# Scan and two MLPs on one core: keys and states of items 0 and 1 move behind the first up product, weight slices from period 6

### Which function is being tuned?

```python
def _attn_ref(q, k, v, alpha):              # 4 batches, 8 heads, 768 tokens, head size 48
    state = zeros((B, H, D, D))
    for t in range(S):
        state = alpha[:, :, t, :, None] * state + einsum('bhd,bhe->bhde', k[:, :, t], v[:, :, t])
        y[:, :, t] = einsum('bhd,bhde->bhe', q[:, :, t], state)

def _moe_ref(x, w_in, w_out):               # x 3072 x 384, w_in 384 x 2048, w_out 2048 x 384
    h = x @ w_in
    return (h * (1.0 / (1.0 + exp(-1.702 * h)))) @ w_out

def _moe2_ref(x, w_in, w_out):
    h = x @ w_in
    return (h - tanh(h)) @ w_out

# y, with the heads joined to 384 columns, goes through _moe_ref, and its result through _moe2_ref
```

### What was edited?

Ahead of up product 0, TensorE no longer transposes the keys of items 0 and 1 nor makes their products into the state. This is now done in `first_states`, which takes the place of the visit of item 2 behind up product 0, with a keys buffer and a PSUM place of its own for each item; ScalarE copies the keys of items 0, 1 and 2 behind the first GELU. The unread products become 6 and 20 in place of 5 and 10 (each is two instructions), and the 20 stand right behind the outputs of item 1. ScalarE still converts slices 0 to 3 ahead of period 0; slices 4 to 15, which came behind GELUs 0 to 3 and 7 to 14, now come behind GELUs 6 to 17, one pair behind each. On VectorE, the key and decay steps ahead of items 2 and 3 come before the state copies of items 0 and 1.

```diff
@@ -225,23 +225,25 @@
         F16 = sb("f16", [PX, SL, 8], where=att)
         S = sb("state", [PX, 2, SL, D], where=att)
         AT0 = sb("scores", [P, 4, C], where=att)
-        KT = sb("keysT", [P, 4, D], where=att)
+        KT0 = sb("keysT", [P, 4, D], where=att)
         MASK = sb("mask", [P, MASKW], I32, where=att)
         IDN = sb("ident", [PX, D], where=att)
         att.close()
 
         SG = [sb(f"sg{n}", [P, TB]) for n in U2]
+        KT = [KT0[:]] + [O[:, m, 0:4 * D].rearrange("p (k e) -> p k e", k=4) for m in (1, 2)]
         AT = [AT0[:], O[:, 0, 0:4 * C].rearrange("p (k t) -> p k t", k=4)]
 
         pX = [pb(f"pX{n}", [P, 4, 256]) for n in U2]
         pZ = [pb(f"pZ{n}", [P, 4, 256]) for n in U2]
         pS1 = [x[:, :, 0:S1W] for x in pX]
-        pP = [x[0:PX, :, S1W:S1W + D] for x in pX]
+        pP = pX[0][0:PX, :, S1W:S1W + D]
+        pP0 = [pZ[1][0:PX, :, (n + 1) * D:(n + 2) * D] for n in U2]
         pS4 = [z[:, :, 0:NW] for z in pZ]
         pS16 = [z[:, :, NW:2 * NW] for z in pZ]
         pY = [z[0:PX, :, 0:C] for z in pZ]
-        pKT = [z[:, :, C:C + D] for z in pZ]
-        pKT0 = [x[:, :, S1W + D:S1W + 2 * D] for x in pX]
+        pKT = pZ[0][:, :, C:C + D]
+        pKT0 = [pZ[1][:, :, 0:D], pZ[1][:, :, 0:D], pKT]
         H0, O0 = (pX[1][:, n:n + 2, :].rearrange("p k x -> p (k x)") for n in (0, 2))
         O1, O2 = (pZ[1][:, n:n + 2, :].rearrange("p k x -> p (k x)") for n in (0, 2))
         pO = [O0, O1, O2]
@@ -250,6 +252,10 @@
         def buf(j):
 
             return int(j == 1)
+
+        def keys_buf(j):
+
+            return j if j <= LEAD else 0
 
         def pH(N):
             return H0 if N < L1B * NF or N % 2 == 0 else H1
@@ -282,7 +288,7 @@
         o_copied, o_stored, out_stored = sem("o_copied"), sem("o_stored"), sem("out_stored")
         block = ctx.enter_context(nc.Block())
 
-        ZEROED = 5
+        ZEROED = 4
         Q_STEPS, Q_R1, Q_AL, Q_R4, Q_R16 = 10, 4, 5, 9, 10
         T_STEPS, T_AL, T_SF1, T_PF4, T_T16, T_SF16 = 12, 4, 3, 7, 8, 11
         PUTS = 9
@@ -623,13 +629,14 @@
             def state_products(j):
                 U, pp = item_of(j)[:2]
                 u = U % 2
-                pe.wait_ge(kt_copied, keys_before(j) + 1)
+                pe.wait_ge(kt_copied, max(2, keys_before(j) + 1))
                 if pp == 0:
                     pe.wait_ge(v_loaded[u], (U // 2 + 1) * 64)
+                out = pP0[j] if j < LEAD else pP
                 for q in range(2):
                     for z, h in TILES:
-                        last = nc.tensor.matmul(pP[buf(j)][head_rows(h), 2 * z + q, :],
-                                                KT[z * C:(z + 1) * C, 2 * (h ^ z) + q, :],
+                        last = nc.tensor.matmul(out[head_rows(h), 2 * z + q, :],
+                                                KT[keys_buf(j)][z * C:(z + 1) * C, 2 * (h ^ z) + q, :],
                                                 V[u][z * C:(z + 1) * C, h, 2 * pp + q, :], start=True, stop=True)
                 return last
 
@@ -662,15 +669,27 @@
                 pe.wait_ge(scores_ready, j)
                 pe.wait_ge(state_step, states_before(j))
                 last = scores_1(j)
-                if j == LEAD:
-                    pe.wait_ge(y_copied, j)
-                    keys_t(j, pKT[0]).then_inc(kt0_done, 1)
                 if made(j):
                     last = state_products(j)
                 last.then_inc(x_done, 1)
                 pe.wait_ge(y_copied, j)
                 scores_4_16(j)
 
+            def first_states():
+
+                pe.wait_ge(consts_loaded, 32)
+                pe.wait_ge(y_copied, LEAD)
+                keys_t(0, pKT0[0]).then_inc(kt0_done, 1)
+                scores_1(2)
+                pe.wait_ge(kt_copied, 1)
+                for j in (1, 2):
+                    keys_t(j, pKT0[j]).then_inc(kt0_done, 1)
+                for j in range(LEAD):
+                    state_products(j).then_inc(p_done, 1)
+                pe.wait_ge(kt_copied, 3)
+                scores_4_16(2)
+                state_products(2).then_inc(x_done, 1)
+
             def item_outputs(j):
 
                 U, pp, bb, ch = item_of(j)
@@ -678,7 +697,7 @@
                 pe.wait_ge(scores_ready, j + 1)
                 keys = LEAD < j + 1 < ITEMS and made(j + 1)
                 if keys:
-                    last = keys_t(j + 1, pKT[0])
+                    last = keys_t(j + 1, pKT)
                 if pp == 0:
                     pe.wait_ge(v_loaded[u], (U // 2 + 1) * 64)
                 if ch:
@@ -792,8 +811,10 @@
                         "p (k t) -> p k t", k=2), start=True, stop=True)
 
             def visit(j):
-                if j > LEAD:
-                    item_outputs(j - 1)
+                if j == LEAD:
+                    first_states()
+                    return
+                item_outputs(j - 1)
                 if j < ITEMS:
                     item_scores(j)
 
@@ -803,16 +824,10 @@
                 scores_4_16(j)
             item_outputs(0)
             pe.wait_ge(w_loaded[0][0], 16)
-            warm_up(pX[0], 5)
+            warm_up(pX[0], 6)
             item_outputs(1)
-            pe.wait_ge(consts_loaded, 32)
-            for j in range(LEAD):
-                keys_t(j, pKT0[j]).then_inc(kt0_done, 1)
-            for j in range(LEAD):
-                state_products(j).then_inc(p_done, 1)
             pe.wait_ge(y_copied, 1)
-            warm_up(pZ[0], 10)
-            pe.wait_ge(state_step, LEAD)
+            warm_up(pZ[0], 20)
             for kind, N in PRODUCTS:
                 if kind == "up":
                     up(N)
@@ -830,14 +845,14 @@
                 act.wait_ge(q_step, U * Q_STEPS + 1)
                 nc.scalar.activation(R4[U % 2][:, :, 0:SLOT], R1[U % 2][:, :, 0:SLOT], ACT.Copy).then_inc(q4_copied, 1)
 
-            def copy_keys(src):
-                nc.scalar.activation(KT[:], src, ACT.Copy).then_inc(kt_copied, 1)
+            def copy_keys(src, dst):
+                nc.scalar.activation(dst, src, ACT.Copy).then_inc(kt_copied, 1)
 
             def copy_outputs(j):
                 U, pp = item_of(j)[:2]
                 act.wait_ge(y_done, j + 1)
                 if LEAD < j + 1 < ITEMS and made(j + 1):
-                    copy_keys(pKT[0])
+                    copy_keys(pKT, KT[0])
                 if pp == 0 and U >= 2:
                     act.wait_ge(y_stored[U % 2], 64 * (U // 2))
                 nc.scalar.activation(Y[U % 2][:, :, 2 * pp:2 * pp + 2, :], pY[buf(j)].rearrange("d (z q) t -> d z q t", z=2),
@@ -884,20 +899,12 @@
             copy_outputs(1)
             act.wait_ge(y_copied, 2)
             store_y(act, 0, (1,))
-            for j in range(LEAD):
-                act.wait_ge(kt0_done, j + 1)
-                act.wait_ge(p_done, j)
-                copy_keys(pKT0[j])
             for F in range(4):
                 two_slices(F)
             queries_at = {VISIT_OF[j + 1] - 1: j // 2 + 1 for j in range(LEAD, ITEMS - 2, 2)}
             for N in range(ALLB * NF):
                 T, f = divmod(N, NF)
-                if VISITS.get(N) == LEAD:
-                    act.wait_ge(kt0_done, LEAD + 1)
-                    act.wait_ge(p_done, LEAD)
-                    copy_keys(pKT[0])
-                elif N in VISITS:
+                if N in VISITS and VISITS[N] > LEAD:
                     copy_outputs(VISITS[N] - 1)
                 act.wait_ge(h_done, N + 1)
                 if freed_by(N):
@@ -906,15 +913,17 @@
                     nc.scalar.activation(g_raw(N), H0[:, 0:width(T)], ACT.Gelu_apprx_sigmoid).then_inc(g_done, 1)
                 else:
                     nc.scalar.activation(SG[N % 2][:], pH(N), ACT.Tanh).then_inc(sg_done, 1)
+                if VISITS.get(N) == LEAD:
+                    for j in range(LEAD + 1):
+                        act.wait_ge(kt0_done, j + 1)
+                        copy_keys(pKT0[j], KT[keys_buf(j)])
                 if T >= PLAIN:
                     act.wait_ge(g_done, N + 1)
                     nc.scalar.activation(GH[:, columns(N)], g_raw(N), ACT.Copy).then_inc(gh_done, 1)
                 if N in queries_at:
                     plain_queries(queries_at[N])
-                if N < 4:
-                    two_slices(4 + N)
-                elif 7 <= N < NF - 1:
-                    two_slices(N + 1)
+                if 6 <= N < NF + 2:
+                    two_slices(N - 2)
                 for M in range(NF - 1, N, NF):
                     if BEHIND[M] == N:
                         act.wait_ge(o_done, M + 1)
@@ -1016,10 +1025,10 @@
                 if not made(j):
                     return
                 if j < LEAD:
-                    dve.wait_ge(p_done, j + 1)
+                    dve.wait_ge(p_done, LEAD)
                 if ch == 0:
                     nc.vector.tensor_copy(S[:, 1, :, :].rearrange("p (z s) e -> p z s e", z=2)[:, :, 2 * pp:2 * pp + 2, :],
```

(11 more changed lines are left out.)

### What does the profiler show before the change?

One profiled execution on the slowest core, in us unless ns is written; L12 is line 12 of the kernel. 1 busy time (PEld: TensorE's weight loads), 2 busy tenths in 40 slices (PEclk: granted clock), 3 DMA queues, 4 the chain that ended last, 5 costly groups with the idle time before them and its releaser, 6 DMA issues.

```text
span 977.2 us, 22232 instructions
## 1 busy us (share of the span) xinstructions
PE 952.2 (97%) x9342; PEld 823.7 (84%) x9342; DVE 544.2 (56%) x1349; ACT 334.1 (34%) x683; POOL 282.5 (29%) x314
## 2 busy tenths in 40 slices
PE   4799999999999999999999999999999999999998
PEld 3799999999999988888888888888888888888886
DVE  7679998878888877776321224334334333343333
ACT  2342333332332332323234554333333333333332
POOL 2554656555665655444001542000000000000000
PEclk9699999999999999999999999999999999999999
DMA  7833242332332432321113322020020010200000
GB/s 159 251 76 73 57 101 55 88 76 55 95 75 55 111 65 56 102 46 23 15 62 122 98 81 89 1 65 1 1 66 1 5 60 1 65 1 1 33 1 33
DMA packets 136533, 59.07 MB, mean 60 GB/s; under 512 B 114288, under 2 KB 131824, under 8 KB 136432
## 3 DMA queue, kind: packets, MB, share of 16 engines
q1 hardware_dynamic: 133616, 55.54, 22.6%
q10 hardware_dynamic: 2816, 2.10, 0.7%
HBM read 43.45 MB, written 14.16 MB: 59 GB/s over the span
## 4 chain that ended last, share of the span: by engine, by line
PE 94%; DVE 3%; DMA 1%; SPq 1%; issue 1%; ACT 0%; DVEq 0%; ACTq 0%
PE pX L741 38%; PE pZ L765 27%; PE pX L765 14%; PE pX L618 3%; PE pX L736 2%; PE pZ L700 2%; PE pZ L645 2%; PE pZ L604 2%; PE pZ L655 1%; PE pX L631 1%; PE pZ L691 1%; DVE scores L1056 1%; DMA w_raw<-w_out 1%; DVE w_lo L1062 1%; SPq L317 0%
## 5 line engine op out<-in xcount | busy, mean ns | idle before, releaser
L741 PE MATMUL pX<-x_hi,w_hi 128*128 128x512 f32 (+2 forms) x624 | 227.7, 365 | 0.7 <-ACT g L906 0.7
L741 PE MATMUL pX<-x_lo,w_hi 128*128 128x512 f32 (+2 forms) x624 | 227.3, 364 | 0.0
L741 PE MATMUL pX<-x_hi,w_lo 128*128 128x512 f32 (+2 forms) x624 | 227.3, 364 | 0.0
L1072 DVE TENSOR_TENSOR g_lo<-g,g_hi 128x512 fp32r<-128x512 f32 (+2 forms) x208 | 133.3, 641 | 155.0 <-ACT g_hi L911 154.8
L1171 DVE TENSOR_TENSOR g<-pX,sg 128x512 f32<-128x512 f32 x96 | 66.3, 691 | 177.7 <-ACT sg L908 177.7
L765 PE MATMUL pZ<-g_hi,w_hi 128*128 128x512 f32 (+2 forms) x414 | 151.0, 365 | 0.0
L765 PE MATMUL pZ<-g_lo,w_hi 128*128 128x512 f32 (+2 forms) x414 | 150.8, 364 | 0.0
L765 PE MATMUL pZ<-g_hi,w_lo 128*128 128x512 f32 (+2 forms) x414 | 150.8, 364 | 0.0
L911 ACT ACTIVATE g_hi<-g 128x512 fp32r<-128x512 f32 (+2 forms) x208 | 121.3, 583 | 78.0 <-DVE g L1171 74.5
L906 ACT ACTIVATE g<-pX 128x512 f32<-128x512 f32 (+3 forms) x144 | 65.6, 456 | 210.1 <-PE pX L741 175.9
L741 PEld LDWEIGHTS pX<-x_hi,w_hi 128*128 128x128 f32 x624 | 117.5, 188 | 17.8 <-ACT g L906 1.1
(11 more groups left out here) (95 smaller groups left out, 1136.9 us busy)
## 6 DMA issues: line engine op xcount, KB each, us to landing
v<-v_l SPq DMA_DIRECT2D x96, 48.0 KB, 2.6
x_raw<-hidden SPq DMA_DIRECT2D x6, 768.0 KB, 5.8
attn_out<-y SPq DMA_DIRECT2D x94, 48.0 KB, 1.8
out_t<-o SPq DMA_DIRECT2D x10, 384.0 KB, 3.4
alpha<-a_t SPq DMA_DIRECT2D x24, 128.0 KB, 3.0
r<-q_t SPq DMA_DIRECT2D x24, 128.0 KB, 3.0
k<-k_t SPq DMA_DIRECT2D x24, 128.0 KB, 3.0
w_raw<-w_in SPq DMA_DIRECT2D x16, 192.0 KB, 2.4
```

The source lines that it names most:

```text
L741: last = nc.tensor.matmul(pH(N)[:, 0:w], win(wp, f, m), XS[T % 2][xp][:, m, 0:w], start=(n == 0), stop=(n == len(terms) - 1))
L1072: nc.vector.tensor_tensor(GL[:, columns(N)], g_raw(N), GH[:, columns(N)].bitcast(F32), ALU.subtract).then_inc(gl_done, 1)
```

### How long did it take before?

| | |
|---|---|
| time, median of 3 runs | 978.44 us (977.95 to 981.07) |
| the profiled execution's own time | 978.98 us |
| its span | 977.2 us |
| TensorE matmul busy | 952.2 us (97%) |
| VectorE busy | 544.2 us (56%) |
| ScalarE busy | 334.1 us (34%) |
| GpSimd busy | 282.5 us (29%) |

### Faster or slower?

The edit hardly moved the run time (-0.25%).

In 20 runs each, taken in turn, the changed kernel has a median of 976.41 us (974.42 to 978.42) and the kernel before 979.2 us (977.85 to 983.08). The ratio is 0.9975, with a 95% interval of 0.9968 to 0.9982: 0.25% faster, where 0.74% was forecast (971.2 of 978.4 us). The profiled execution took 975.90 us, with a span of 974.1 us.

The account below looks back on a forecast made before the run. TensorE, busy for 97% of the span, was taken to bound the kernel, with other things setting the pace before about 47 us. Gain 6.9 + 0.7 - 0.4 = 7.2 us: 978.4 to 971.2 us, range 968.8 to 974.5 us.

Parts of the forecast that it names:

- 6.9 us on the end of TensorE's wait for the conversion of slice 4: Up products 1 to 3 run straight on, so the visit of item 3 starts at 35.4, not 42.31 us.
- The clock term: Fuller clock over the visit of item 3 and four periods after: up to 1.44 us, half counted, 0.7 us gained.
- 0.4 us for queries and weights needed sooner than they land: Loss of 0.4 us set against the gain, for item 4's queries and weight loads now needed before they land.
- All of it ahead of a stretch in which TensorE is full, so it should reach the end: The whole 7.2 us gain comes before TensorE hardly stops (after about 47 us), so it should shorten the total time.
- The way to a slower time: Twenty unread products at half clock make item 2's scores late; loads then hold the clock low: about 982.5 us, slower 0.05.

Follow-up runs that it names:

- A trial to tell whether the place in the instruction stream decides it: Changed kernel with 5 and 10 unread products in place of 6 and 20, plus 11 of 8 columns behind the 5: 978.54 us, ratio 1.0000.

### Why was the prediction wrong?

**The main cause.** The change takes away the stop of 4.23 us that it acts on, in front of up product 2, and TensorE is 8.7 us ahead of the kernel before at 43 and at 51 us. Of that lead, 4.0 us are lost between 51 and 64 us, because ScalarE, which works in its order, stands at its copy of the queries of unit 3 (items 6 and 7). That copy waits for a product on GpSimd, which comes behind GpSimd's work on the same unit's keys, and these land late. Behind the copy wait the transposed keys that TensorE needs for item 5. With nothing but the queries and keys of unit 3 loaded ahead of the last weights, the changed kernel has no such loss and took 973.94 us, ratio 0.9939 to the kernel before, against 976.41 us and 0.9975 for the change as it was made. With nothing but ScalarE's copy of those queries put two periods later it took 974.65 us, ratio 0.9949. So this wait costs 1.8 to 2.5 us of the time (976.41 - 974.65, 976.41 - 973.94), about half of the 4.4 us by which the gain fell short of the forecast (7.2 us forecast, 2.8 us measured). The rest was missing even without the wait: the lead of 8.7 us doesn't reach the end whole in any of these kernels.

**The gain where the change acts: right, and larger than said.** The prediction put 6.9 us on the end of TensorE's wait for the conversion of slice 4, and 0.7 us on the clock: 7.6 us, where 7.24 + 1.43 = 8.67 us were measured. TensorE's visit of item 3 (the outputs of item 2 and the scores of item 3) moved from 42.24 to 35.00 us, within the 34.9 to 35.9 us forecast. The clock term was half of what came back: over 42 to 47 us it is 1.00 granted in place of 0.60, the visit of item 4 follows after 8.29 us (9.72 before), and the lead there is 8.67 us (51.96 - 43.29).

**What carries it.** The prediction took the conversions to be the cause, and that held. Made alone in the kernel before, their move brought the visit of item 3 to 36.10 us, 6.1 of the 7.2 us, and gave a ratio of 0.9976; taken back out of the changed kernel, it left 1.0020. That 0.9976 is so near 0.9975 is in part luck: with the conversions alone the lead went in a stop of 3.20 us at 47 us that the whole change doesn't have. With the conversions and the earlier load of unit 3's keys, both in the kernel before, the ratio was 0.9943, and with the rest of the change as well 0.9939: no worth of the rest of the change can be measured in the time. Keys, states and unread products bring up product 0 from 27.64 to 25.52 us, but the load of w_out (where the conversions stand early) and VectorE's scores (0.62 us of wait at the visit of item 3) set what follows. With 5 and 10 unread products in place of 6 and 20, the visit of item 3 came 0.78 us later and the ratio was 0.9974, the same within its interval.

**The step that failed: 0.4 us for queries and weights needed sooner than they land.** The prediction worked this term out from no row, and it was ten times too small. The lead fell from 60.24 - 51.57 = 8.67 us at the visit of item 5 to 68.53 - 63.84 = 4.69 us at that of item 6, by 3.98 us: a wait of 2.25 us, and the rest mostly the low clock behind it (0.63 over 56 to 60 us). The prediction looked at the weights and at item 4's queries; what was late was unit 3's keys. Before, the second and last part of them was issued at 48.5 us and took 3.7 us, so it landed near 52.2 us, and GpSimd took the keys at 54.10 us, when TensorE released it. After, it was issued at 44.4 us behind 1.5 MB of weights and took 7.0 us, so it landed near 51.4 us, and GpSimd had the keys at 51.64 us. Ahead of the weights the same load took 3.7 us, and GpSimd had the keys at 47.27 us. Issued 4.1 us sooner, the keys landed 0.8 us sooner, for an engine that was 8.7 us ahead.

The Trainium skill says this of the rings of a queue such as SyncE's (DMA: Bandwidth & Descriptors, Queues, rings and completion order): on each DMA engine the descriptors of a ring are consumed in ring order. By that rule the 7.0 against 3.7 us is a load standing behind the weights, and the traces agree: issued ahead of them it took 3.7 us.

**The same step: nobody was meant to wait for these keys yet.** They belong to items 6 and 7, and TensorE stood at item 5. The way led through ScalarE, which runs in its order: the copy of unit 3's queries stood at 54.16 us after 3.55 us of idle time, and item 5's transposed keys were copied behind it, at 55.20 us. With the copy of the queries behind them, item 5's keys were copied at 52.95 us and the wait was gone, though the loads were as late as ever (GpSimd had the keys at 51.31 us). The Trainium skill (TensorE: Matmul & The Clock Gate, Architectural detail: the array is 16× 32×32, not 1× 128×128) calls ScalarE's queue strictly first in, first out; by that rule one early wait holds up all that follows, and the trace agrees: nothing ran on ScalarE in the 3.55 us ahead of 54.16 us.

**"All of it ahead of a stretch in which TensorE is full, so it should reach the end": failed too.** A full stretch hands on what reaches it, but the lead also ran into loads that don't move with TensorE. Of the 4.69 us left, 0.85 us more went near 189 us, where TensorE waits 0.87 us for a copy of keys that ScalarE makes behind its high part of x:

```profile
189.26 0.40 PE L638 MATMUL pX<-v,keysT 64*48 64x48 f32 x16 [0.87 <-ACT keysT L849]
```

x was loaded 3.48 us earlier than before (183.54 against 187.02 us), while TensorE was 4.67 us ahead at its visit there (191.32 - 186.65). The last store was issued 3.84 us earlier (970.16 against 974.00 us), and the span ends 3.94 us after that issue where it was 3.20 us. The sum is 8.67 - 3.98 - 0.85 - 0.74 = 3.10 us, the difference of the two spans (977.2 - 974.1). Why x is loaded later relative to TensorE, and why the last store takes longer to end, was not tried.

**Even without the wait, 7.2 us would not have come.** With unit 3's loads ahead of the weights, the lead of 8.7 us met VectorE at the start of block 2, the first token block that uses split weights: TensorE waited 1.39 us there (at 94 us) for the low part of x, and 1.08 us at 187 us for a copy of keys, and the last store was issued 5.86 us earlier (974.00 - 968.14), not 8.7.

**The way to a slower time did not come.** The prediction's way to about 982.5 us was twenty unread products at half clock until after 29 us. They ran at a granted clock of 1.00, 40 instructions in 4.73 us, and up product 0 began at 25.52 us.

**What stays open.** In three kernels with the conversions moved and ten unread products (the conversions alone, the conversions with the earlier load of unit 3, and the changed kernel with ten), the lead was lost at another place: in a stop of 2.2 to 3.2 us between 47 and 51 us, after seven or eight of sixteen alike score products of item 4, put down to issue, with a DMA share of 1.00 to 1.14 over 46 to 50 us. The whole change has no such stop in its profiled execution, with a share of 1.19. Its 20 runs spread over 4.0 us, and whether some of them have it is not known. A trial to tell whether the place in the instruction stream decides it came out late by 4 us and answered nothing.

### What carries over to other kernels?

When a stop near the start is taken away, list the transfers and waits of the next 20 us with their times of issue and landing, and hold them against the new, earlier time of each use: a load behind others in a queue may hardly move (here 0.8 us for an issue 4.1 us sooner). Look also at what an in-order engine does for later work (here a copy for the next unit) ahead of what TensorE needs now; once data are late, its place in that order is the cost. What reaches the end is what each such meeting leaves of the lead, here 2.8 to 5.2 us of 8.7 us, so a gain that is summed at its source needs a term for each of them.

### What did the runs show of the hardware that was not expected?

- TensorE can stop for about 3 us in the middle of a run of alike products with nothing that the profile shows to wait for. With the conversions moved alone it was 3.20 us, over 47.25 to 50.45 us, with 7 of 16 products done; with the conversions moved and unit 3's loads ahead of the weights, both in the kernel before, 2.16 us; with ten unread products in the changed kernel, 2.98 us. In all three a packet of the queue of instructions starts between 47 and 48 us, with a DMA share of 1.04 to 1.32 in that microsecond. But such a packet starts among full DMA engines without any stop too: between 46 and 47 us in the kernel before (share 0.98), between 48 and 49 us in the whole change (share 1.43). So the meeting alone doesn't bring the stop, and its cause is open. The Trainium skill (Runtime: NRT & Kernel Launch, Instruction fetch mechanics) says that instructions are fetched by DMA in blocks of 16 KiB; the profile's page agrees (1.21 MB in 74 packets, 16.4 KB each), and the section expects the cost of a block to be mostly hidden, which these stops would contradict if they are such fetches.
- An unread product gets only a little cheaper with fewer columns. From 15.94 us on, ten TensorE instructions of 128 columns took 2.50 us, 250 ns each, and 22 of 8 columns behind them took the rest of 7.00 us, 205 ns each. The same instruction isn't equally long everywhere at a granted clock of 1.00: in the whole change the 12 of 128 columns from 16.06 us on took 2.93 us, 244 ns each, with 333 ns for each weight load, and the 40 from 19.69 us on took 4.73 us, 118 ns each, with 192 ns. Why was not tried.
- The granted clock can fall behind an idle stretch and not in it. With ten unread products, TensorE was busy for 0.32 of 2 us over 24 to 26 us at a granted clock of 1.00, and the clock was 0.50 over 28 to 30 us, when it was busy throughout. In the stop of 3.20 us with the conversions alone it fell within it: 1.00 over 48 to 49 us, 0.55 over 49 to 50 us.
